# Eighteen block products of the gated maximum computed as fifteen, over tiles of 384 tokens

## The chip, the cores and the metric

One core of one Trainium2 chip runs one program: TensorE (PE, with its weight loads as PEld), VectorE (DVE), ScalarE (ACT), GpSimd (POOL) and SyncE (SP), which issues every DMA of this kernel. The metric is the device time of one execution in microseconds, the median of three runs.

## The reference

`q`, `k`, `v`, `a_re`, `a_im` of shape (4, 8, 768, 48) go through a complex-gated linear attention. Its output is reshaped to `x`, 3072 tokens by 384, and two feed-forward layers follow:

```
h = x @ w_in                                  # 384 -> 2048
x = elu(h) @ w_out                            # 2048 -> 384
h = max(max(x @ w1, x @ w2), x @ w3)          # 384 -> 768, three times
out = h @ w_fin                               # 768 -> 384
```

Everything is float32. The kernel computes each matrix product as three `fp32r` products: each operand is split into a rounded high part and the rest (low), and high*high, high*low and low*high are added up in PSUM.

## The kernel before

Tokens are processed transposed: features lie on the 128 partitions, tokens along the free dimension. A chunk is `T` = 512 columns (4 batches x 128 positions), and there are `NT` = 6 of them.

**First part** (to about 601 us). Attention and the first layer run together. For each of 96 hidden chunks `g`, TensorE makes `first(g)` (9 matmuls of 512 columns; in the first 16 chunks 18 of 256 columns, since the first token chunk is cut into two halves) and, two chunks later, `second(g - 2)`. Between them, ScalarE, VectorE (`elu_g`) and ScalarE make the ELU and its high part, and GpSimd its low part (`low_g`). Attention pieces are put between the chunks by a table of positions (`AT`). In the last 16 chunks there is no attention left: the three weights w1, w2, w3 are loaded (`war`) and split (`w123_low`), and the result of the first layer, which was stored to DRAM (`store_x2`), is loaded back (`load_x2`) and split for its first chunk.

**Second part** (from 601.23 us). For each chunk `i` and each of `C2` = 6 groups of 128 hidden features `c`, `chunk(i, c)` makes three sums, one for each weight, each of 3 feature blocks x 3 split products = 9 matmuls of 128x128 by 128x512, into three PSUM banks (two sets of three alternate, `of_set`). ScalarE copies the first sum to `hm` (`copy_first`), VectorE takes the maximum with the second and the third (two `tt` with `ALU.max`), ScalarE makes the high part `hh` and GpSimd the low part `hl`. After six groups, and one group of the next chunk, the last product with `wfh`/`wfl` follows: 3 output blocks x 6 x 3 = 54 matmuls of 512 columns. ScalarE copies each block out (`osb`), and SP stores it. In all the second part has 36 x 27 = 972 matmuls for w1, w2, w3 and 6 x 54 = 324 for the last product.

The order on each engine is the program's order. A wait stands in front of the instruction that needs it, and everything behind it on that engine waits too. All matmuls pass through one helper, line 1243; two-operand VectorE instructions through line 947, ScalarE activations through line 704, GpSimd's low parts through line 593.

Of the kernel before, what the change touches and what calls it, by code (L numbers as in the profile page):

```python
# [18 lines left out]
def build(nc, q, k, v, a_re, a_im, w_in, w_out, w1, w2, w3, w_fin, out):  # L19
    P = 128  # L20
# [89 lines left out]
    GR = 3  # L110
    LNEXP = "natural_log_exp_and_others"

    ctx = ExitStack()
    with ctx:
# [6 lines left out]
        x2_rows = nc.dram_tensor("x2_rows", (NT, P, KC, T), f32, kind="Internal").ap()  # L121
# [14 lines left out]
        xh = sb("xh", [P, 2, KC, T], f32r)  # L136
# [7 lines left out]
        xl = sb("xl", [P, 2, KC, T], f32r)  # L144
# [30 lines left out]
        s1 = ExitStack()  # L175
        ar = sb("ar", [P, PAIR, W], f32, s1)
# [23 lines left out]
        s3 = ExitStack()  # L200
        wah = sb("wah", [P, 3, KC, F2], f32r, s3)
        tmp = ExitStack()
        war = sb("war", [P, 3, KC, F2], f32, tmp)
        tmp.close()
        wal = sb("wal", [P, 3, KC, F2], f32r, s3)
        x2r = sb("x2r", [P, 2, KC, T], f32, s3)
        s3.close()
        s2.close()
        hm = sb("hm", [P, 2, T])
        hh = sb("hh", [P, C2, T], f32r)  # L210
        hl = sb("hl", [P, C2, T], f32r)
        osb = sb("osb", [P, 2, T])
        wfh = sb("wfh", [P, C2, DM], f32r)
        tmp = ExitStack()
        wfr = sb("wfr", [P, C2, DM], f32, tmp)
        tmp.close()
        wfl = sb("wfl", [P, C2, DM], f32r)

# [17 lines left out]
        l_wa, l_wf = sem("w123_loaded"), sem("w_fin_loaded")  # L236
# [22 lines left out]
        l_x2 = [sem("x2_loaded0"), sem("x2_loaded1")]  # L259
        wahi, wal_v, wal_p = sem("w123_high"), sem("w123_low_dve"), sem("w123_low_pool")  # L260
        wfhi, wflo = sem("w_fin_high"), sem("w_fin_low")
        xhi, xlo = sem("x2_high"), sem("x2_low")
        p123, p1c, mx1, mx2 = sem("three_products"), sem("first_copied"), sem("max_of_two"), sem("max_of_three")
# [152 lines left out]
        def of_set(n):  # L416
            return (5, 6, 7) if n % 2 == 0 else (2, 0, 1)

        @block.sync
        def _(sp):
# [75 lines left out]
            def store_x2(i):  # L498
                sp.wait_ge(x2a, 2 * (i + 2))
                sp.wait_ge(x2v, i + 2)  # L500
                sp.dma_start(x2_rows[i], x2s[:, i % 2, :, :]).then_inc(s_x2, 16)
# [42 lines left out]

            for x in range(FIRST_POS, LAST_POS):
                attention(x)

            emptied(sp, "y", 2 * NU - 1)
            for n, w in enumerate((w1, w2, w3)):
                sp.dma_start(war[:, n, :, :], w).then_inc(l_wa, 16)  # L550

            def load_x2(i):
                sp.wait_ge(s_x2, 16 * (i + 1))
                if i >= 2:
                    sp.wait_ge(xlo, KC * (i - 1))
                sp.dma_start(x2r[:, i % 2, :, :], x2_rows[i]).then_inc(l_x2[i % 2], 16)

            load_x2(0)
            load_x2(1)
            store_x2(NT - 2)  # L560
            sp.wait_ge(down, NG)
            sp.dma_start(wfr[:, :, :], w_fin).then_inc(l_wf, 16)
            store_x2(NT - 1)
            for i in range(NT):
                if i + 2 < NT:
                    load_x2(i + 2)
                for kk in range(KC):
                    n = KC * i + kk
                    sp.wait_ge(fev, n + 1)
                    sp.dma_start(out[i, kk], osb[:, n % 2, :]).then_inc(o_s[n % 2], 16)  # L570
            for z in range(2):
                sp.wait_ge(o_s[z], 16 * (NT * KC // 2))
# [4 lines left out]
        def _(pool):  # L577
# [93 lines left out]
            for g in range(NG):  # L671
                for x in after(2 * g):
                    attention(x)
                low_g(g)
                for x in after(2 * g + 1):
                    attention(x)
                s = g - (NG - C1)
                if s in (6, 8, 10, 12):
                    w123_low(s - 5)
                if s in (13, 14, 15):  # L680
                    x2_low(0, s - 13)

            pool.wait_ge(wfhi, 1)
            low(wfl[:, :, :], wfr[:, :, :], wfh[:, :, :]).then_inc(wflo, 1)

            def hidden_low(i, c):
                n = C2 * i + c
                pool.wait_ge(hhi, n + 1)
                if i >= 1:
                    pool.wait_ge(fin, KC * i)  # L690
                low(hl[:, c, :], hm[:, n % 2, :], hh[:, c, :]).then_inc(hlo, 1)

            for i in range(NT):
                for c in range(C2):
                    hidden_low(i, c)
                    if 1 <= c <= KC and i + 1 < NT:
                        x2_low(i + 1, c - 1)
# [4 lines left out]
        def _(act):  # L702
# [140 lines left out]
            def w123_high(n):  # L843
                act.wait_ge(l_wa, 48)
                func(wah[:, n // KC, n % KC, :], war[:, n // KC, n % KC, :], ACT.Copy).then_inc(wahi, 1)
# [37 lines left out]
            for g in range(NG + AHEAD):  # L883
# [11 lines left out]
                s = g - (NG - C1) - 5  # L895
                if 0 <= s < 3 * KC:
                    w123_high(s)
# [4 lines left out]
            def copy_first(i, c):  # L902
                n = C2 * i + c
                act.wait_ge(p123, 3 * n + 1)
                if n >= 2:
                    act.wait_ge(hlo, n - 1)
                func(hm[:, n % 2, :], bank[of_set(n)[0]][:, :], ACT.Copy).then_inc(p1c, 1)

            def high_h(i, c):
                act.wait_ge(mx2, C2 * i + c + 1)  # L910
                if i >= 1:
                    act.wait_ge(fin, KC * i)
                func(hh[:, c, :], hm[:, (C2 * i + c) % 2, :], ACT.Copy).then_inc(hhi, 1)

            copy_first(0, 0)
            high_h(0, 0)
            act.wait_ge(l_wf, 16)
            func(wfh[:, :, :], wfr[:, :, :], ACT.Copy).then_inc(wfhi, 1)
            for i in range(NT):
                for c in range(1, C2):  # L920
                    copy_first(i, c)
                    high_h(i, c)
                if i + 1 < NT:
                    copy_first(i + 1, 0)
                for kk in range(KC):
                    n = KC * i + kk
                    act.wait_ge(fin, n + 1)
                    if n >= 2:
                        act.wait_ge(o_s[n % 2], 16 * (n // 2))
                    func(osb[:, n % 2, :], bank[3 + n % 2][:, :], ACT.Copy).then_inc(fev, 1)  # L930
                if i + 1 < NT:
                    high_h(i + 1, 0)
# [4 lines left out]
        def _(dve):  # L937
# [194 lines left out]
            def w123_low(n):  # L1132
                dve.wait_ge(wahi, n + 1)
                tt(wal[:, n // KC, n % KC, :], war[:, n // KC, n % KC, :], wah[:, n // KC, n % KC, :].bitcast(f32),
                   ALU.subtract).then_inc(wal_v, 1)

            def x2_high(i, kk):
                dve.wait_ge(l_x2[i % 2], 16 * (i // 2 + 1))
                if i < 2:
                    dve.wait_ge(up, C1 * (NT - 1 + i))  # L1140
                else:
                    dve.wait_ge(p123, 3 * C2 * (i - 1))
                nc.vector.tensor_copy(xh[:, i % 2, kk, :], x2r[:, i % 2, kk, :]).then_inc(xhi, 1)
# [65 lines left out]
            for g in range(NG + AHEAD):  # L1209
# [10 lines left out]
                if s in (5, 7, 9, 11, 13):  # L1220
                    w123_low(s - 5)
                if s in (12, 13, 14):
                    x2_high(0, s - 12)

            x2_copy(TILES - 1, 1)
            for i in range(NT):
                for c in range(C2):
                    n = C2 * i + c
                    dve.wait_ge(p1c, n + 1)
                    dve.wait_ge(p123, 3 * n + 2)  # L1230
                    tt(hm[:, n % 2, :], bank[of_set(n)[1]][:, :], hm[:, n % 2, :], ALU.max).then_inc(mx1, 1)
                    dve.wait_ge(mx1, n + 1)
                    dve.wait_ge(p123, 3 * n + 3)
                    tt(hm[:, n % 2, :], bank[of_set(n)[2]][:, :], hm[:, n % 2, :], ALU.max).then_inc(mx2, 1)
                    if 1 <= c <= KC and i + 1 < NT:
                        x2_high(i + 1, c - 1)
# [4 lines left out]
        def _(pe):  # L1241
# [142 lines left out]
            def chunk(i, c):  # L1384
                n = C2 * i + c
                cols = slice(c * P, (c + 1) * P)
                if c == 0:
                    pe.wait_ge(xlo, KC * (i + 1))
# [77 lines left out]
```

## Time and profile before

| | |
|---|---|
| median of 3 runs | 899.99 us (899.89 to 900.01) |
| span of the profiled execution | 898.3 us |
| first part, to the first matmul with `wah` | 601.2 us |
| second part, to the start of the last copy | 293.8 us |
| last copy and store | 3.3 us |
| busy over the span: PE, DVE, ACT, POOL | 93%, 47%, 54%, 35% |

A row of the timeline is: start in us, duration in us, engine, line, operation, output<-inputs with shapes, count; in brackets the idle time of the engine before it and what ended that. A matmul's duration overlaps that of the next, so its pace is read from the distance of two starts. The profiled execution's time outside its span is taken as the difference of the median and the span, 1.7 us.

### The profile page before, as it was taken

To read this page: it belongs to the slowest core of one execution; us is meant where nothing else is said; L and a number is where in the kernel's file an instruction comes from. 1 tells how busy PE (TensorE), PEld (TensorE's weight loads), DVE (VectorE), ACT (ScalarE), POOL (GpSimd) and SP (SyncE) were. 2 spreads that over 40 slices of the span, in tenths; PEclk is the share of its full clock that TensorE was granted. 3 is DMA by queue.
4 is the path that set the end of the run, shared out by engine and by line. 5 is a ranking of instruction groups with operands and counts; after the bars stand their busy time and mean duration, and the time that the engine had idled before them with its cause. 6 is when DMAs were issued, how large, how long until landed. Compare 5 with 4: busy or idle time off the path is not lost.

```text
span 898.3 us, 14185 instructions
## 1 busy us (share of the span) xinstructions
PE 834.2 (93%) x5584; PEld 712.9 (79%) x5584; DVE 425.3 (47%) x628; ACT 488.2 (54%) x731; POOL 318.1 (35%) x254
## 2 busy tenths in 40 slices
PE   0168989899999999999999999999999999999998
PEld 0158979888888888888888888888888888888886
DVE  6679795857475747574757422333112121202120
ACT  7778778586868686868686535643121121112111
POOL 1064643534343434343434323555122131313021
PEclk9998999999999999999999999999999999999999
DMA  7684353453435352534352533011010202000000
GB/s 301 167 220 127 94 177 92 144 159 111 140 93 161 108 144 90 165 104 134 100 168 66 161 119 147 0 49 75 13 59 0 71 1 71 0 36 1 24 13 35
DMA packets 70146, 88.43 MB, mean 98 GB/s; under 512 B 15296, under 2 KB 52672, under 8 KB 69568
## 3 DMA queue, kind: packets, MB, share of 16 engines
q1 hardware_dynamic: 70080, 87.53, 31.8%
q8 instruction: 44, 0.72, 0.4%
q14 instruction: 22, 0.18, 0.1%
HBM read 59.13 MB, written 28.39 MB: 97 GB/s over the span
## 4 chain that ended last, share of the span: by engine, by line
PE 85%; issue 4%; ACT 4%; POOL 3%; DVE 3%; DMA 1%; SPq 0%; DVEq 0%; ACTq 0%; POOLq 0%
PE bank L1243 83%; ACT t L704 2%; POOL gl L593 1%; PE bank L1258 1%; DMA ai<-in_a_im 1%; DVE t L944 1%; POOL wol L593 1%; POOL t L590 1%; DVE t L947 1%; DVE sc L947 0%; ACT L707 0%; ACT cs L704 0%; ACT woh L704 0%; ACT sn L704 0%; ACT xh L704 0%
## 5 line engine op out<-in xcount | busy, mean ns | idle before, releaser
L593 POOL TENSOR_TENSOR gl<-ge,gh 128x512 fp32r<-128x512 f32 x96 | 131.5, 1373 | 246.1 <-ACT gh L704 246.1
L947 DVE TENSOR_TENSOR hm<-bank,hm 128x512 f32<-128x512 f32 x72 | 49.8, 692 | 225.0 <-PE bank L1243 223.2
L1243 PE MATMUL bank<-gh,woh 128*128 128x512 f32 (+1 forms) x336 | 125.1, 372 | 1.2 <-POOL gl L593 1.2
L1243 PE MATMUL bank<-xh,wah 128*128 128x512 f32 x324 | 126.0, 389 | 0.0
L1243 PE MATMUL bank<-xl,wah 128*128 128x512 f32 x324 | 126.0, 389 | 0.0
L1243 PE MATMUL bank<-xh,wal 128*128 128x512 f32 x324 | 126.0, 389 | 0.0
L1243 PE MATMUL bank<-xh,wih 128*128 128x512 f32 (+1 forms) x336 | 123.5, 368 | 2.6 <-DVE ge L944 1.3
L1243 PE MATMUL bank<-xh,wil 128*128 128x512 f32 (+1 forms) x336 | 121.2, 361 | 0.0
L1243 PE MATMUL bank<-xl,wih 128*128 128x512 f32 (+1 forms) x336 | 121.1, 361 | 0.0
L1243 PE MATMUL bank<-gl,woh 128*128 128x512 f32 (+1 forms) x336 | 121.0, 360 | 0.0
L1243 PE MATMUL bank<-gh,wol 128*128 128x512 f32 (+1 forms) x336 | 120.9, 360 | 0.0
L593 POOL TENSOR_TENSOR hl<-hm,hh 128x512 fp32r<-128x512 f32 x36 | 46.5, 1292 | 204.3 <-ACT hh L704 204.3
L944 DVE SCALAR_TENSOR_TENSOR ge<-ge,bank 128x512 f32<-128x512 f32 x96 | 65.8, 686 | 104.8 <-ACT ge L704 104.0
L704 ACT ACTIVATE ge<-bank 128x512 f32<-128x512 f32 x96 | 57.0, 594 | 85.5 <-PE bank L1243 82.5
L704 ACT ACTIVATE t<-t 128x768 f32<-128x768 f32 (+1 forms) x117 | 91.8, 790 | 10.7 <-DVE t L947 3.2
L704 ACT ACTIVATE hh<-hm 128x512 fp32r<-128x512 f32 x36 | 22.7, 631 | 129.2 <-DVE hm L947 129.2
L1243 PE MATMUL bank<-qt,kt 96*128 96x128 f32 x384 | 50.5, 288 | 41.4 <-DMA kt<-k_cols 36.2
L704 ACT ACTIVATE gh<-ge 128x512 fp32r<-128x512 f32 x96 | 60.1, 626 | 43.0 <-DVE ge L944 23.2
L1243 PEld LDWEIGHTS bank<-qt,kt 96*128 96x128 f32 x384 | 49.3, 203 | 42.9 <-issue 41.7
L1243 PEld LDWEIGHTS bank<-gh,woh 128*128 128x128 f32 x336 | 63.7, 190 | 14.8 <-issue 4.5
L1243 PEld LDWEIGHTS bank<-xh,wih 128*128 128x128 f32 x336 | 64.1, 191 | 12.4 <-issue 2.1
L1243 PEld LDWEIGHTS bank<-xh,wil 128*128 128x128 f32 x336 | 64.0, 190 | 9.5
(86 smaller groups left out, 1524.5 us busy)
## 6 DMA issues: line engine op xcount, KB each, us to landing
q_cols<-qp SPq DMA_DIRECT2D x24, 384.0 KB, 2.8
k_cols<-kp SPq DMA_DIRECT2D x24, 384.0 KB, 3.5
qt<-q_cols SPq DMA_DIRECT2D x24, 384.0 KB, 4.2
kt<-k_cols SPq DMA_DIRECT2D x24, 384.0 KB, 3.7
vv<-in_v SPq DMA_DIRECT2D x12, 448.0 KB, 5.3
qd<-in_q SPq DMA_DIRECT2D x12, 384.0 KB, 5.1
kd<-in_k SPq DMA_DIRECT2D x12, 384.0 KB, 6.3
x_rows<-x2s SPq DMA_DIRECT2D x6, 768.0 KB, 5.4
```

The costliest lines, as they stand in the source:

```text
L590: return nc.gpsimd.tensor_tensor(dst, a, b, op)
L593: return nc.gpsimd.tensor_tensor(dst, whole, high.bitcast(f32), ALU.subtract)
L704: return nc.scalar.activation(dst, src, f, **kw)
L944: return nc.vector.scalar_tensor_tensor(out=dst, in0=a, scalar=s, in1=b, op0=op0, op1=op1)
L947: return nc.vector.tensor_tensor(dst, a, b, op)
L1243: return nc.tensor.matmul(dst, lhsT, rhs, start=start, stop=stop)
L1258: last = nc.tensor.transpose(dst[:, h * D2:(h + 1) * D2], kt[:, n % 2, HB * z + h, :], ident[0:D2, 0:D2])
```

## The change

The 3072 tokens are now four pairs `p` of 2 x 384 tokens. For each pair and each hidden group `c` (together `n` = 6p + c, 24 in all), the 3 weights x 3 feature blocks x 2 token halves would need 18 block products. They are replaced by 15 products of a sum of weight blocks with a sum of token blocks. Each of the 15 is one `three(...)`: 3 matmuls of 384 columns. The last product has 6 x 6 x 3 matmuls of 384 columns a pair.

A product is no longer summed alone: six products (4, 13, 10, 11, 1, 7) follow each other into one bank (role B2), five (8, 2, 3, 5, 12) into another (B1), two (9, 0) into a third (E), and 6 and 14 have banks of their own (G, F). Between two products into one bank the sum so far must be read: by one of five ScalarE copies (`COPY_AT`) or by one of thirteen VectorE joins (`SUB_AT`; ten read PSUM; the maxima `m35`, `h1` and `h0` read two SBUF tiles). `READ` says which read a product waits for, `RELEASE` which join gives up a bank. The positions give the order on each engine: a hidden group begins every `PERIOD` = 30 positions, and its products lie from 0 to 52, so that those of two groups alternate.

```diff
+    HT = 384
+    NP = NT * T // (2 * HT)
+    STARTS = {4: "B2", 8: "B1", 6: "G", 14: "F", 9: "E"}
+    READ = {13: "a0", 10: "a1", 11: "c3", 1: "r", 7: "c0", 2: "b0", 3: "c5", 5: "b2", 12: "u", 0: "e0"}
+    RELEASE = {"G": "q", "F": "p", "B2": "v", "B1": "c4", "E": "c1"}
+    ORD = (8, 4, 6, 13, 14, 2, 9, 10, 3, 11, 5, 0, 1, 12, 7)
+    PERIOD = 30
+    PAIR_POS = 5 * PERIOD + 68
+    PRODUCT_AT = {8: 0, 4: 4, 6: 6, 13: 12, 14: 18, 2: 24, 9: 26, 10: 28, 3: 32, 11: 38, 5: 40, 0: 44, 1: 46, 12: 50, 7: 52}
+    COPY_AT = {"b0": 5, "a0": 9, "a1": 17, "e0": 31, "b2": 37}
+    SUB_AT = {"q": 20, "p": 24, "c5": 29, "c3": 33, "m35": 36, "r": 43, "u": 45, "c1": 49, "c0": 51, "h1": 52, "c4": 55, "v": 58, "h0": 60}
+    HIGH_AT = {"hh1": 54, "hh0": 63}
+    LOW_AT = {"hl1": 58, "hl0": 67}
+    FINAL_EARLY = {5 * PERIOD + 32: 0, 5 * PERIOD + 38: 1, 5 * PERIOD + 52: 2}
 ...
+            def product(n, m):          # TensorE
+                p, c = divmod(n, C2)
+                role = ROLE[m]
+                if m in STARTS:
+                    bank_given_up(pe, turn_of(n, role) - 8)
 ...
+                elif READ[m] in COPY_AT:
+                    pe.wait_ge(cop, cop_at[READ[m], n])
+                else:
+                    pe.wait_ge(sub, sub_at[READ[m], n])
 ...
+                three(bank_of(n, role), high, low_, y_high(m), y_low(m), m in STARTS, True, m not in STARTS).then_inc(made, 1)
 ...
+            for p in range(NP):         # TensorE
+                for x in range(PAIR_POS):
+                    if x in FINAL_EARLY:
+                        final(p, 0, FINAL_EARLY[x])
+                    for m in ORD:
+                        if due(x, PRODUCT_AT[m]) is not None:
+                            product(C2 * p + due(x, PRODUCT_AT[m]), m)
 ...
+            for p in range(NP):         # VectorE
+                for x in range(PAIR_POS):
 ...
+                    if due(x, SUB_AT["c0"]) is not None:
+                        n = C2 * p + due(x, SUB_AT["c0"])
+                        joined(n, "u")
+                        join(temp(n, "e0"), product(n, 1), temp(n, "e0"), ALU.subtract)
+                    if due(x, SUB_AT["c1"]) is not None:
+                        n = C2 * p + due(x, SUB_AT["c1"])
+                        joined(n, "r")
+                        join(temp(n, "b2"), temp(n, "b2"), product(n, 0), ALU.add)
 ...
+                    if p == 0 and x % 2 == 1 and 1 <= x < 1 + 2 * 8:
+                        w_low(1, 7 + x // 2)
+                    if p == 0 and x % 3 == 2 and 20 <= x < 20 + 3 * 13:
+                        w_sum(2, (x - 20) // 3)
+                    if p == 0 and x % 6 == 3 and 63 <= x < 63 + 6 * 8:
+                        w_low(2, 2 * ((x - 63) // 6))
+                if p + 1 < NP:
+                    for m in Y_ORDER:
+                        x_sum(p + 1, m)
+                    for j in range(NM):
+                        x_sum_low(p + 1, j)
```

The sums of weights (13 VectorE instructions of 128x256 for each of three parts of the hidden groups, `w_sum`) and their splits (15 copies on ScalarE, `w_high`; 15 subtractions, `w_low`) replace the plain splits of w1, w2, w3. The first part's worth is done within the last 16 chunks of the first part, with the first pair's token sums (`x_sum`, 12 of 128x384) and splits; so is most of the second part's. The rest of it, and the third part, lie in the first pair's loop (29 VectorE instructions; on GpSimd 7 low parts and 6 of `wfl`, which was one instruction). For each later pair, 12 sums and 15 low parts (`x_sum`, `x_sum_low`) stand behind the joins of the pair before. The result of the first layer is stored as `x2_cols` (rows by feature) and loaded in six DMAs of 128x384 a pair; the weights come in 9 + 9 DMAs. `hid_a`, `hid_b` take the place of `hh`, `hl`; the output is stored in blocks of 384 columns. At the start of a pair, ScalarE's order is copies `b0`, `a0`, ...; at the start of the second part they stand behind `x2_copy` (two copies of 128x512) and one `x_sum_high`.

## Rows read from the trace of the kernel before

**Rows 1.** The page, busy time, share of span, instructions of each engine.

```profile
PE 834.2 (93%) x5584; PEld 712.9 (79%) x5584; DVE 425.3 (47%) x628; ACT 488.2 (54%) x731; POOL 318.1 (35%) x254
```

**Rows 2.** The chain that ended last: start, us, what; its last long piece.

```profile
599.03 296.15 PE bank L1243 x1305
```

**Rows 3.** Windows: us, then busy time (count) by engine, granted clock, DMA share, GB/s.

```profile
601.20:895.00 293.80, 293.80 (x1297) 243.06 (x1295) 57.25 (x88) 56.92 (x92) 70.34 (x52) 1.00 0.10 33
895.00:898.30 3.30, 0.17 (x1) 0.00 (x0) 0.00 (x0) 0.60 (x1) 0.00 (x0) 0.88 0.21 79
```

**Rows 4.** Timeline of TensorE: matmuls of 256 columns, 19 from first to last.

```profile
138.94 0.28 PE L1243 MATMUL bank<-gh,woh 128*128 128x256 f32 x1
...
141.10 0.28 PE L1243 MATMUL bank<-xh,wih 128*128 128x256 f32 x1
```

**Rows 5.** Groups by shape: weight loads of the second part; maxima.

```profile
L1243 PEld LDWEIGHTS bank<-xh,wah 128*128 128x128 f32 x324 | 60.8, 188 | 12.6
L947 DVE TENSOR_TENSOR hm<-bank,hm 128x512 f32<-128x512 f32 x72 | 49.8, 692 | 225.0 <-PE bank L1243 223.2 <-ACT hm L704 1.9
```

**Rows 6.** Timeline: a sum's last matmul, and its reader on ScalarE, on VectorE.

```profile
603.06 0.39 PE L1243 MATMUL bank<-xh,wal 128*128 128x512 f32 x1
603.48 0.60 ACT L704 ACTIVATE hm<-bank 128x512 f32<-128x512 f32 x1 [0.96 <-PE bank L1243]
...
605.10 0.39 PE L1243 MATMUL bank<-xh,wal 128*128 128x512 f32 x1
605.59 0.69 DVE L947 TENSOR_TENSOR hm<-bank,hm 128x512 f32<-128x512 f32 x1 [3.47 <-PE bank L1243]
```

**Rows 7.** Timeline of VectorE: 384-column instructions in a row.

```profile
15.80 0.55 DVE L944 SCALAR_TENSOR_TENSOR t<-t 128x384 f32<-128x384 f32 x1
16.41 0.56 DVE L944 SCALAR_TENSOR_TENSOR t<-ar,t 128x384 f32<-128x384 f32 x1
...
57.50 0.54 DVE L947 TENSOR_TENSOR qp<-qd,cs 128x384 f32<-128x384 f32 x1
...
58.90 0.54 DVE L947 TENSOR_TENSOR kp<-kd,sn 128x384 f32<-128x384 f32 x1
...
97.27 0.54 DVE L947 TENSOR_TENSOR xl<-bank,xh 128x384 fp32r<-128x384 f32 x1
97.74 0.60 DVE L1091 COPY st<-bank 96x448 f32<-96x448 f32 x1
```

**Rows 8.** Timeline: a matmul that waited for GpSimd, and the next.

```profile
98.64 2.78 POOL L593 TENSOR_TENSOR gl<-ge,gh 128x512 fp32r<-128x512 f32 x1
101.48 0.38 PE L1243 MATMUL bank<-gh,woh 128*128 128x256 f32 x1 [1.15 <-POOL gl L593]
101.70 0.28 PE L1243 MATMUL bank<-gl,woh 128*128 128x256 f32 x1
```

**Rows 9.** ScalarE: copies from SBUF, from PSUM (groups); the last two `x2_copy` (timeline).

```profile
L704 ACT ACTIVATE hh<-hm 128x512 fp32r<-128x512 f32 x36 | 22.7, 631 | 129.2 <-DVE hm L947 129.2
L704 ACT ACTIVATE kr<-bank 128x384 f32<-128x384 f32 x40 | 17.4, 480 | 4.8 <-PE bank L1258 4.8
601.43 1.09 ACT L704 ACTIVATE x2s<-bank 128x512 f32<-128x512 f32 x2 [3.82 <-PE bank L1243]
```

**Rows 10.** Timeline: VectorE with two SBUF operands beside GpSimd; a GpSimd instruction of 384 columns.

```profile
102.81 1.29 POOL L593 TENSOR_TENSOR gl<-ge,gh 128x512 fp32r<-128x512 f32 x1
103.49 1.03 DVE L947 TENSOR_TENSOR qp<-qd,cs 128x384 f32<-128x384 f32 x1 [3.19 <-ACT cs L704]
...
97.67 1.02 POOL L590 TENSOR_TENSOR kd<-kd,sn 128x384 f32<-128x384 f32 x1
```

**Rows 11.** Timeline of VectorE in the last 16 chunks.

```profile
579.93 0.69 DVE L944 SCALAR_TENSOR_TENSOR ge<-ge,bank 128x512 f32<-128x512 f32 x1 [3.39 <-ACT ge L704]
```

**Rows 12.** Timeline: the last matmul and the last copy.

```profile
894.78 0.39 PE L1243 MATMUL bank<-hh,wfl 128*128 128x512 f32 x1
895.20 0.60 ACT L704 ACTIVATE osb<-bank 128x512 f32<-128x512 f32 x1 [3.48 <-PE bank L1243]
```

More of the change, by code:

```diff
@@ L414, in pairs, with ranks @@
             return t.rearrange("p (j d) -> p j d", d=DP)
-        def of_set(n):
-            return (5, 6, 7) if n % 2 == 0 else (2, 0, 1)
+        def ranks(where):
+            order = sorted((PERIOD * c + pos, what, c) for what, pos in where.items() for c in range(C2))
+            return {(what, C2 * p + c): len(order) * p + k + 1 for p in range(NP) for k, (_, what, c) in enumerate(order)}
+        made_at, cop_at, sub_at = ranks(PRODUCT_AT), ranks(COPY_AT), ranks(SUB_AT)
+        hhi_at, hlo_at = ranks(HIGH_AT), ranks(LOW_AT)
@@ new lines, in due, with turn_of, turn_of_final, bank_of @@
+        def due(x, pos):
+            c, behind = divmod(x - pos, PERIOD)
+            return c if behind == 0 and 0 <= c < C2 else None
+        RING2 = (5, 6, 7, 0, 1, 2, 3, 4)
+        PER_PAIR = 5 * C2 + 2 * KC
+        def turn_of(n, role):
+            p, c = divmod(n, C2)
+            return PER_PAIR * p + 5 * c + ROLES.index(role)
+        def turn_of_final(p, j):
+            return PER_PAIR * p + 5 * C2 + j
+        def bank_of(n, role):
+            return bank[RING2[turn_of(n, role) % 8]][:, 0:HT]
@@ L899, in _ @@
+                if s == 16:
+                    x_sum_high(0, 12)
+                if s == 17:
+                    x_sum_high(0, 13)
             x2_copy(TILES - 1, 0)
             x2_copy(TILES - 1, 2)
[L902 to L932, printed above, removed]
+            x_sum_high(0, NM - 1)
@@ L1219, in _ @@
                 s = g - (NG - C1)
[L1220 to L1223, printed above, removed]
-            x2_copy(TILES - 1, 1)
[L1226 to L1236, printed above, removed]
+                if s in (3, 4):
+                    for k in range(7 * (s - 3), min(7 * (s - 2), 13)):
+                        w_sum(0, k)
@@ new lines, in final @@
+            def final(p, j, c):
+                t, kk = 1 - j // KC, j % KC
+                n = C2 * p + c
+                cols = slice(kk * P, (kk + 1) * P)
+                if c == 0:
+                    bank_given_up(pe, turn_of_final(p, j) - 8)
+                pe.wait_ge(hlo, hlo_at[f"hl{t}", n])
+                if p == 0 and j == 0:
+                    pe.wait_ge(wflo, c + 1)
+                last = three(bank_of_final(p, j), wfh[:, c, cols], wfl[:, c, cols], hid(c, t, 0), hid(c, t, 1),
+                             c == 0, c == C2 - 1)
+                if c == C2 - 1:
+                    last.then_inc(fin, 1)
```

649 lines of the change are left out of this document (514 added, 135 removed).

## The prediction

> **What bounds the kernel now.** I read the page first: PE is busy 93% of the span, the next engine 54% [rows 1]. The chain that ended last closes with one unbroken piece on TensorE from 599.03 us, 296.15 us long [rows 2]: in the second part nothing else is waited for. The window from 601.2 to 895.0 says the same, PE busy 293.80 of 293.80 us with 1297 matmuls, VectorE 57 us, ScalarE 57, GpSimd 70, granted clock 1.00, which is the 2.4 GHz level [rows 3]. So the second part lasts as long as its matmuls at their pace, 293.80 / 1297 = 0.2265 us for 512 columns. What comes before 601.2 us is hardly touched, and 3.3 us come after [rows 3]. What counts is how many matmuls there are, how fast narrower ones follow each other, and whether TensorE starts to wait, since the change ties its order to the readers of its banks.
>
> **The change part by part.**
>
> *Matmuls.* 972 + 324 of 512 columns go; 24 x 15 x 3 = 1080 and 4 x 108 = 432 of 384 columns come. No 384-column matmul is in the trace, but 256-column ones are: 18 steps in 2.16 us, 0.120 us each [rows 4]. Half-way between 0.120 and 0.2265 lies 0.1733 us. 1512 x 0.1733 = 262.0 us against 1296 x 0.2265 = 293.5: **31.5 us less** if TensorE never waits. The bounds of the pace are its neighbours' fixed cost: 0.160 + 0.0133 either way, so it is nearly sure unless the weight load binds. A weight load takes 0.188 us in the rows of the second part [rows 5], longer than 0.173, but the 256-column matmuls with the same 128x128 weights kept 0.120; so I take it as hidden. The Trainium skill (TensorE: Matmul & The Clock Gate, sections "LDWEIGHTS (loading the stationary operand)" and "The mechanism") has a load cost columns / 1.2 ns and overlap running matmuls only where the row group differs. By it, an estimate, 216 more loads of 107 ns would take 23 us of the gain back. The 256-column pace disagrees with it.
>
> *From a product to its reader and back.* With 512 columns ScalarE starts 0.42 us after a sum's last matmul starts, VectorE 0.49 [rows 6]; with 384 it is 0.05 less, so counted from a product's first of three matmuls (2 x 0.173 more) ScalarE starts at 0.72 and VectorE at 0.78. A VectorE instruction of 384 columns lasts 0.55, but the next starts 0.47 after it where it needs nothing of it, with a PSUM operand too, and 0.61 after it where it does [rows 7]. A matmul follows the end of what it waited for by 0.06 (98.64 + 2.78 = 101.42 to 101.48), and the one behind it comes 0.10 late, 0.22 instead of 0.12, since its weights were not there early [rows 8]. A step of TensorE, one product, is 3 x 0.1733 = 0.52.
>
> *The join c0 before product 7.* In positions, product 0 is at 44, 1 at 46, then 14 of the next group, 12 at 50, 7 at 52; 7 goes into the bank that `c0` must read first. VectorE's order is c1 (49), q of the next group (50), c0 (51). From the start of product 0: c1 at 0.78, q at 1.25, c0 at 1.72 (its own product would allow 0.52 + 0.78 = 1.30), ended at 2.27, seen by TensorE at 2.33. Product 7 is due at 4 x 0.52 = 2.08. So TensorE waits 0.25 + 0.10 = 0.35 us. The last group of a pair has no q behind it and an early piece of the last product ahead of 7, so it doesn't. 20 x 0.35 = **7.0 us**. Bounds: 0 (c1 and q done sooner) to 0.63 (three joins 0.61 apart: 2.00 + 0.55 + 0.06 - 2.08 + 0.10).
>
> *The other waits in the loop.* VectorE's 13 joins take 13 x 0.47 + 0.14 = 6.2 us of a period of 7.8 + 0.35. They come in a bunch: from c1 ten start at 0.47 distance, h0 the ninth, 3.74 after c1. `e0`'s copy takes a temporary that h0 has read; then ScalarE makes hh0, b0 and b2, and product 5 waits for b2: 0.55 + 0.04 + 0.38 + 0.42 + 0.38 + 0.48 + 0.06 = 2.31 us after h0 starts. (A 384-column copy from PSUM lasts 0.48, one from SBUF by the 512-column 0.63 and 0.60 some 0.04 more, and of two copies the second starts 0.11 before the first ends [rows 6, 9].) Product 5 is due 13 steps + 0.35 = 7.11 after product 0, b2 is seen at 0.78 + 3.74 + 2.31 = 6.83, and the weights want it some 0.2 ahead: it fits with 0.1 to spare. Product 3 behind c5 has 0.2. I take 0 for these; whatever delays VectorE's bunch by more shows at once.
>
> *Start of a pair.* Products 8, 4, 6, 13 follow at once there. Copy a0 (after b0) ends at 0.52 + 0.72 + 0.48 = 1.72, product 13 is due at 1.56: 0.22 + 0.10 = 0.32, three times 1.0. In the first pair ScalarE is at `x2_copy` until 602.52 [rows 9], then one split, b0 and a0: ended at 603.7, while 13 is due at 601.23 + 1.56 = 602.79: 1.05.
>
> *Extra work in the first pair.* 29 VectorE instructions of 256 columns, 0.33 each (0.47 less 128 columns at the 0.14 between 0.55 and 0.69 [rows 5, 7]), are 9.7 us beside 6 x 6.2 = 37.2: 46.9, against 46.8 of products. One stands between q and c0 of the first group: 0.33. The rest, with GpSimd's 13 extra instructions beside, I put at 2.5 (0 to 8, if all of it is on the path). From 1.0 + 1.05 + 0.33 + 2.5 come **4.9 us**.
>
> *Between pairs.* 27 sums and low parts are 27 x 0.47 = 12.7 us on VectorE behind h0, and TensorE has 18.7 us of the last product (108 x 0.1733) meanwhile. ScalarE's last three splits stand behind its fourth output copy, some 5 us before the next pair. Cost 0; without that cover it would be up to 12.7 x 3.
>
> *Last 16 chunks of the first part.* VectorE sits idle 3.39 us before each `elu_g` that nothing stands in front of [rows 11], one for every 18 x 0.2265 = 4.08. The sums put there ask for up to 3.1 us a chunk beside GpSimd's 1.3, so it lags by 1 to 1.5 for a while; an ELU may be 3.9 late before TensorE, two chunks ahead, notices. Cost 0 (0 to 3). SP issues 9 weight DMAs instead of 3 and 6 for tokens early: the first sum comes 15 us after them; 0. The first h1 waits for the last store of the first layer, issued a dozen us before it and on its way alone; 0, and its landing time past that if it is late.
>
> *End.* The last copy has 384 columns: 0.12 less [rows 9, 12].
>
> *Sum.* 601.2 + 262.0 + 7.0 + 4.9 = 875.1; 3.3 - 0.1 behind it: a span of 878.3 for the one of 898.3. The 1.7 us between the profiled span and the median of the runs, 899.99, I keep: **880.0 us**.
>
> **Rivals.**
> *No waits (16%).* The schedule hides c0 as well: 880.0 - 11.9 = 868.1. For it: VectorE is idle before c1, so a shorter latency than 0.78 would help directly. Against: q stands ahead of c0, whatever c1 does.
> *Joins at full distance (9%).* If each join costs 0.61, c0 costs 0.63 and h0 comes 8 x 0.14 = 1.1 later, b2 then 0.7 too late for product 5: 1.3 us a group, 26 + 4.9 us of waits, 899. For it: every join waits for a semaphore; against: instructions with such waits keep 0.47 [rows 7].
> *GpSimd locks out the maxima: slower (8%).* A VectorE instruction with two SBUF operands that meets a running GpSimd instruction waits until that has ended: 1.03 instead of 0.55, where 0.61 of it lay beside `gl` [rows 10]. h1 and h0 are such, both in the bunch, and hl1, hl0 last 1.02 each [rows 10]. Met in full both times, a group is 2.0 longer less 0.1 of spare: 24 x (0.35 + 1.9) + 4.9 = 59 us of waits, 927. It decides from waits of 31.5 / 24 = 1.3 us a group, that is 1.0 of lock. Against: hl1 starts 2.55 after c1 and ends at 3.57, h0 starts at 3.74; a margin of 0.17 only. The Trainium skill (SBUF — State Buffer, section "Who interferes with whom") gives the same rule, that whichever was issued first keeps the shared pair of ports.
> *Weight loads bind (2%).* At 0.188 a matmul: 1512 x 0.188 = 284.3, with some 6 us of waits 896. Against: the 256-column rows.
>
> **How the numbers follow.** The likeliest case (63%) is 872 to 888 by its own bounds: waits of 4 to 20 us. "No waits" adds the lower end, 868; towards joins at full distance the upper end is 893. Outside are the lock, the far end of the full distance, and a rest of 2%. A change of 0.2% (1.8 us) is what can be told from none: faster 0.88, the same 0.03 (part of the 899), slower 0.09.
>
> **What would show it.** In the second part: matmul starts 0.173 apart; gaps of some 0.3 us before product 7 (in the table of waits: PE for a VectorE join, 20 to 25 times) and one of 1 us for a ScalarE copy near 603; PE otherwise unbroken; `first(g)` and `second(g)` at their old times to 601.2. Wrong would be: a pace other than 0.173, a start of the second part later than 602, waits for joins over 1 us a group, or maxima of 1 us and more behind GpSimd.

## The result, and the profile after

The changed kernel takes **888.62 us** (median of four runs, 887.04 to 889.57) against 900.0 us in the same session (899.89 to 901.35): a ratio of 0.9872, 95% interval 0.9858 to 0.9886. The forecast was 880.0 us within 868 to 893, faster; the direction, the range and the likeliest case's mechanism hold, but 31.5 us of matmuls were taken out and only 11.4 us of time, and the likeliest case's own bounds, 872 to 888, are passed by 0.6.

The page's busy times (columns as in [rows 1]):

```profile
PE 813.6 (92%) x5800; PEld 731.6 (83%) x5800; DVE 610.1 (69%) x1030; ACT 552.7 (62%) x934; POOL 299.8 (34%) x256
```

PE is busy 20.6 us less, VectorE 184.8 us more. TensorE is no longer unbroken to the end. The windows of the second part and of the tail, as in [rows 3]:

```profile
604.05:883.49 279.44, 271.95 (x1513) 260.44 (x1511) 212.11 (x425) 113.69 (x260) 61.20 (x61) 1.00 0.10 33
883.49:886.50 3.01, 0.17 (x1) 0.00 (x0) 0.00 (x0) 0.49 (x1) 0.00 (x0) 1.00 0.18 65
```

The second part starts 2.85 us later than the 601.20 of [rows 3] and lasts 279.4 us for 293.8. 1512 matmuls at 0.1733 us are 262.0; some 17 us are gaps. The chain that ended last shows where they stand (start, us, what), the last of the first pair and then one whole pair:

```profile
655.13 25.93 PE bank L1705 x147
681.63 7.57 PE bank L1705 x42
690.31 7.05 PE bank L1705 x39
698.47 7.05 PE bank L1705 x39
706.64 7.05 PE bank L1705 x39
714.81 7.05 PE bank L1705 x39
722.97 25.93 PE bank L1705 x147
```

A group comes every 8.17 us (698.47 to 706.64), where its 45 matmuls at 0.1733 take 7.80. One such break in the timeline (TensorE, then VectorE):

```profile
706.22 0.34 PE L1705 MATMUL bank<-yh,z03l 128*128 128x384 f32 x1
706.64 0.44 PE L1705 MATMUL bank<-yh,z03h 128*128 128x384 f32 x1
706.92 0.34 PE L1705 MATMUL bank<-yl,z03h 128*128 128x384 f32 x1
```
```profile
705.10 0.56 DVE L1176 TENSOR_TENSOR tm<-tm,bank 128x384 f32<-128x384 f32 x1 [0.54 <-PE bank L1705]
705.57 1.01 DVE L1176 TENSOR_TENSOR tm<-bank,tm 128x384 f32<-128x384 f32 x2
706.50 0.55 DVE L1176 TENSOR_TENSOR had<-tm 128x384 f32<-128x384 f32 x1
```

`c1` starts at 705.10, `q` and `c0` behind it in 1.01 us and end at 706.58; product 7 starts at 706.64, 0.42 after the matmul before it for 0.173, and its second matmul 0.28 later for 0.173. That is 0.25 + 0.10, as forecast. The four pairs as windows (each from the wait at product 13 of a pair to the next; the first row starts nine matmuls earlier):

```profile
604.05:681.63 77.58, 71.46 (x389) 66.50 (x387) 67.13 (x137) 37.19 (x89) 24.46 (x25) 1.00 0.12 40
681.63:749.47 67.84, 67.37 (x378) 65.11 (x378) 52.85 (x105) 27.98 (x63) 12.30 (x12) 1.00 0.11 36
749.47:817.37 67.90, 67.42 (x378) 65.20 (x378) 52.85 (x105) 27.98 (x63) 12.30 (x12) 1.00 0.11 36
817.37:885.20 67.83, 65.86 (x369) 63.63 (x369) 39.28 (x78) 21.03 (x46) 12.14 (x12) 1.00 0.05 18
```

The first pair takes 77.58 - 9 x 0.1733 = 76.0, 8.2 more than the next. Two kinds of wait stand in it. One is TensorE behind a join that VectorE made late between its extra instructions. The longest (two groups of these instructions on VectorE, then TensorE):

```profile
606.26 2.77 DVE L1176 TENSOR_TENSOR z03l<-z03r,z03h 128x256 fp32r<-128x256 f32 x8
609.40 0.75 DVE L1176 TENSOR_TENSOR z45r<-z45r,wr 128x256 f32<-128x256 f32 x2
611.48 0.44 PE L1705 MATMUL bank<-yh,z03h 128*128 128x384 f32 x1 [1.14 <-DVE tm L1176]
```

The other is `h0`, a maximum of two SBUF tiles, beside one of GpSimd's 13 extra instructions. It is long three times in the first pair (630.63, 639.97 and 648.71; GpSimd, VectorE and the copy `e0` behind `h0` of the first):

```profile
630.33 1.01 POOL L776 TENSOR_TENSOR wfl<-wfr,wfh 128x384 fp32r<-128x384 f32 x1
630.63 1.12 DVE L1176 TENSOR_TENSOR had<-tm 128x384 f32<-128x384 f32 x1
631.84 0.49 ACT L878 ACTIVATE tm<-bank 128x384 f32<-128x384 f32 x1 [2.10 <-DVE had L1176]
```

In the first part, TensorE waits for a load of `v` that SP issued at 469.85, behind the store of x and all six early token loads (SP's queue, then TensorE), and for `gl` of one of the last ELUs (third fence):

```profile
464.72 0.53 SPq L672 DMA_DIRECT2D x_cols<-x2s  x1
465.30 4.39 SPq L720 DMA_DIRECT2D xr<-x_cols  x6
469.85 0.33 SPq L625 DMA_DIRECT2D vv<-in_v  x1
```
```profile
476.66 0.42 PE L1705 MATMUL bank<-sc,vv 128*32 128x128 f32 x8 [1.27 <-DMA vv<-in_v]
```
```profile
601.88 0.50 PE L1705 MATMUL bank<-gh,woh 128*128 128x512 f32 x1 [1.07 <-POOL gl L776]
```

### The profile page after: what moved, and what is told of

Read it like the earlier page. It is cut to its first block, busy times and chain, and to the rows that moved or that the text cites. A ratio compares the mean times of both kernels' runs of the same rounds, so it can differ in the third digit from the quotient of the medians.

```text
span 886.5 us, 15842 instructions
## 1 busy us (share of the span) xinstructions
PE 813.6 (92%) x5800; PEld 731.6 (83%) x5800; DVE 610.1 (69%) x1030; ACT 552.7 (62%) x934; POOL 299.8 (34%) x256
## 4 chain that ended last, share of the span: by engine, by line
PE 71%; ACT 8%; issue 7%; DVE 7%; POOL 3%; DMA 2%; SPq 1%; DVEq 0%; ACTq 0%; POOLq 0%
PE bank L1705 70%; ACT t L878 3%; DVE tm L1176 2%; POOL gl L776 2%; ACT ge L878 1%; DMA ai<-in_a_im 1%; PE bank L1720 1%; DVE t L1173 1%; POOL wol L776 1%; POOL t L773 1%; DMA vv<-in_v 1%; DVE t L1176 1%; ACT L881 1%; ACT tm L878 1%; ACT gh L878 1%
## 5 line engine op out<-in xcount | busy, mean ns | idle before, releaser
L776 POOL TENSOR_TENSOR gl<-ge,gh 128x512 fp32r<-128x512 f32 x96 | 134.1, 1400 | 255.5 <-ACT gh L878 255.3
L878 ACT ACTIVATE tm<-bank 128x384 f32<-128x384 f32 x120 | 55.4, 492 | 74.3 <-PE bank L1705 56.6
L1705 PE MATMUL bank<-yh,z03h 128*128 128x384 f32 x240 | 83.3, 347 | 6.9 <-DVE tm L1176 2.8
L776 POOL TENSOR_TENSOR hid_a<-had,hid_a 128x384 fp32r<-128x384 f32 x32 | 32.5, 1017 | 166.2 <-ACT hid_a L878 166.2
L1176 DVE TENSOR_TENSOR tm<-bank,tm 128x384 f32<-128x384 f32 x144 | 76.0, 552 | 16.9 <-ACT tm L878 14.7
L1705 PE MATMUL bank<-yh,z03l 128*128 128x384 f32 x240 | 80.5, 335 | 0.0
L1705 PE MATMUL bank<-yl,z03h 128*128 128x384 f32 x240 | 80.4, 335 | 0.0
L1176 DVE TENSOR_TENSOR tm<-tm,bank 128x384 f32<-128x384 f32 x96 | 52.8, 550 | 31.8 <-PE bank L1705 16.1
```

Of the source, the lines that this page charges most:

```text
L776: return nc.gpsimd.tensor_tensor(dst, whole, high.bitcast(f32), ALU.subtract)
L878: return nc.scalar.activation(dst, src, f, **kw)
L1176: return nc.vector.tensor_tensor(dst, a, b, op)
L1705: return nc.tensor.matmul(dst, lhsT, rhs, start=start, stop=stop, skip_group_check=onto)
```

## The experiments

Each ran in three rounds beside the kernel before, which gave 898.2 to 902.0 us there. "Gaps" are what the distance of two matmul starts has over 0.1733 us, summed where that is over 0.08, from the start of the second part to its end in the profiled execution; the changed kernel has 16.6 us, 10.0 in the first pair and 2.2 in each other.

**1. `q` behind `c0`.** Takes away the join ahead of `c0`.

```diff
-    SUB_AT = {"q": 20,
+    SUB_AT = {"q": 23,
```

> The join q of the next group is moved from between c1 and c0 to behind h1 (position 23 for 20); nothing else. The theory that c0 is late because q stands ahead of it: c0 starts 1.30 us after product 0 for 1.72, ends 0.2 before product 7 is due, and the gaps of 0.36 us before product 7 (20 of them) go: a pair of the second part takes 66.1 us for 67.9, the whole 881 to 883 us for 888.6. The rival, that the 0.36 us is a fixed price of adding onto a bank that was just read, whatever stands ahead of c0: 888.6 as before.

Measured: 886.74 us (885.87 to 887.01), ratio 0.9856 [0.9841, 0.9871]. Missed. The wait ahead of product 7 is gone, but two others came into each group (weight loads that start late):

```profile
706.70 0.19 PEld L1705 LDWEIGHTS bank<-yh,z03h 128*128 128x128 f32 x1 [0.27 <-DVE tm L1176]
708.93 0.19 PEld L1705 LDWEIGHTS bank<-yh,z03h 128*128 128x128 f32 x1 [0.17 <-ACT tm L878]
```

The first is product 3 behind `c5`, the second product 5 behind the copy `b2`. Their 0.1 to 0.2 us of room had been made by the stall itself: with product 7 on time, products 3 and 5 are due 0.35 earlier, and VectorE's bunch of joins is not. A later pair is even 0.3 us longer than before the edit (68.11 for 67.84):

```profile
679.10:747.21 68.11, 68.04 (x379) 65.26 (x379) 53.48 (x105) 27.99 (x63) 12.32 (x12) 1.00 0.11 36
```

So in the loop the edit gained nothing. The profiled time is 1.7 us lower: 1.4 in the first pair and 1.1 by an earlier start of the second part, which the edit does not touch, less 0.8 in the other pairs.

**2. `h1` ahead of `c0`.** One more join ahead of `c0`.

```diff
-    "c1": 49, "c0": 51, "h1": 52,
+    "c1": 49, "c0": 53, "h1": 52,
```

> The other way round: h1 is put ahead of c0 as well (order c1, q, h1, c0). By the theory each join ahead of c0 costs 0.47 us: gaps before product 7 of about 0.83 us for 0.36, 20 times, 9.4 us more: 898 us. By the rival of a fixed price: 888.6. If TensorE's wait were set by the end of the whole bunch of joins, which is as long as before: also 888.6.

Measured: 896.0 us (894.51 to 896.93), 0.9959 [0.9944, 0.9974]; gaps 24.9 us. The wait of each group grew from 0.36 to 0.82:

```profile
706.80 0.44 PE L1705 MATMUL bank<-yh,z03h 128*128 128x384 f32 x1 [0.55 <-DVE tm L1176]
```

One join of 0.47 us ahead of `c0` costs 0.47 a group, and in pairs 1 to 3 it is paid in full, in the last group too: 2.7 us a pair. So the wait is VectorE's order, and neither a fixed price nor the end of the whole bunch. The first pair's gaps stayed (10.1 for 10.0), so the time rose by 7.4 us and not by the 9.4 expected.

**3. GpSimd beside `h0`.** In pairs 1 to 3, one more 384-column instruction of GpSimd behind `hl1` (its output is not used).

```diff
...
                 low(hid(n % C2, t, 1), hid_raw(n % C2, t), hid(n % C2, t, 0)).then_inc(hlo, 1)
+                if t == 1 and n >= C2:
+                    pool.wait_ge(extra, n - C2)
+                    low(yh[:, 0, :], wfl[:, 0, :].bitcast(f32), wfh[:, 0, :]).then_inc(extra, 1)
```

> In pairs 1 to 3 GpSimd makes one more low part of 128x384 (of other data, into an unused place) right behind hl1, so that it runs from about 0.2 us before h0 to 0.8 us after h0's start. If a VectorE instruction with two SBUF operands waits for a running GpSimd instruction, h0 takes 1.3 us for 0.55, and the copies e0, b0, b2 and product 5 behind it come 0.8 later with 0.1 to spare: 0.7 to 0.9 us a group, five groups in each of three pairs, 10 to 13 us: 899 to 902. If GpSimd's work beside the joins is free: 888.6.

Measured: 897.55 us (896.11 to 898.62), 0.9972 [0.9961, 0.9983]; gaps 25.4 us. The way was as expected, the size 9 us for 10 to 13. GpSimd, `h0`, and product 5 behind the copy `b2`:

```profile
702.23 1.01 POOL L776 TENSOR_TENSOR yh<-wfl,wfh 128x384 fp32r<-128x384 f32 x1
```
```profile
702.52 1.14 DVE L1179 TENSOR_TENSOR had<-tm 128x384 f32<-128x384 f32 x1
```
```profile
705.47 0.44 PE L1708 MATMUL bank<-yh,z03h 128*128 128x384 f32 x1 [0.28 <-ACT tm L881]
```

`h0` takes 1.14 us for 0.55 and TensorE stalls 0.55 to 0.58 a group at product 5. So the mechanism of the third rival is real, and the margin of 0.17 us that kept it away in the forecast measured 0.26 in the changed kernel (`hl1` ended at 700.53, `h0` started at 700.79). The Trainium skill (SBUF — State Buffer, section "Who interferes with whom") has this as an exclusive lock of the ports that the two engines share; this trace agrees: `h0` ends 0.42 us behind the end of the GpSimd instruction (703.66 and 703.24), and takes 1.14 us for 0.55.

**4. Token loads 20 positions later.**

```diff
-                if x == LAST_POS - 24:
+                if x == LAST_POS - 4:
```

> Edit: in the last stretch of the first part, the second part's first six token loads are issued at LAST_POS-4 instead of LAST_POS-24, nothing else. Theory (the load of v stands behind these six loads and TensorE waits 1.3 us for it at 470 us): that wait goes, the exponential-linear steps run about 1.3 us earlier from there on, the second part starts near 602.7 us instead of 604.05, and the time is about 887.3 us against 888.6. Rival (the wait is a chance of that one profiled execution): 888 to 889 us, no change.

Measured: 886.58 us (885.92 to 887.16), 0.985 [0.9834, 0.9867]. The wait for `v`, 0.77 to 1.42 us in the seven profiles with the early loads, is in none of the four with the later ones. SP issues `v` 0.7 us behind the store of x, not 5.1:

```profile
463.35 0.52 SPq L672 DMA_DIRECT2D x_cols<-x2s  x1
464.04 0.65 SPq L625 DMA_DIRECT2D vv<-in_v  x1
```

The second part starts at 601.36, 2.7 us earlier, but most of that is not the edit's: in these eleven profiles SP issues that store anywhere from 462.5 to 466.2 us. Counted from the store, the second part starts 138.9 to 139.5 us later with the early loads and 138.0 to 138.3 with the later ones (runs 4, 7, 8 and 10). So the early loads cost some 1.0 us. The medians differ by 2.0; the rest of that is not shown to be theirs.

**5. GpSimd's extra instructions behind `hl0`.**

```diff
+    AFTER_HL0 = {68: (0, 1, 2), 98: (3, 4, 5), 128: (6, 7, 8), 158: (9, 10, 11), 188: (12,)}
...
-                    if p == 0 and x % 6 == 4 and 70 <= x < 70 + 6 * 7:
-                        w_low_pool(2, 2 * ((x - 70) // 6) + 1)
-                    if p == 0 and x % 16 == 8 and 72 <= x < 72 + 16 * C2:
-                        w_fin_low((x - 72) // 16)
+                    for k in AFTER_HL0.get(x, ()) if p == 0 else ():
+                        if k < 7:
+                            w_low_pool(2, 2 * k + 1)
+                        else:
+                            w_fin_low(k - 7)
```

> In the first pair GpSimd's 13 extra low parts (7 of the weights' sums, 6 of w_fin) are put behind hl0 instead of around hl1, where VectorE reads two SBUF operands only once in some 4 us. If the first pair's waits of 0.5 to 1.3 us for a ScalarE copy come from h0 standing behind a GpSimd instruction, these go: the first pair takes 73 us for 75.8, the whole 885.5 to 887. If they come from VectorE's own 29 extra instructions: no more than 0.5 us less.

Measured: 885.7 us (884.64 to 887.02), 0.9844 [0.9827, 0.986]; gaps 15.3 us. The three long `h0` are short again,

```profile
630.42 0.54 DVE L1178 TENSOR_TENSOR had<-tm 128x384 f32<-128x384 f32 x1
639.46 0.55 DVE L1178 TENSOR_TENSOR had<-tm 128x384 f32<-128x384 f32 x1
647.64 0.55 DVE L1178 TENSOR_TENSOR had<-tm 128x384 f32<-128x384 f32 x1
```

and the waits of 0.55 behind ScalarE at 643 and 652 us are gone. The first pair is 1.5 us shorter, not the 2.8 expected. Its waits at products 8 and 3 behind VectorE's joins stay (3.6 us in sum for 3.5), and these joins stand among VectorE's own 29 extra instructions.

**6. Joins in another order.** `c0` ahead of `q`, the maximum `h1` and its high and low part (`hh1`, `hl1`) late.

```diff
...
-    SUB_AT = {"q": 20, "p": 24, "c5": 29, "c3": 33, "m35": 36, "r": 43, "u": 45, "c1": 49, "c0": 51, "h1": 52, "c4": 55, "v": 58, "h0": 60}
-    HIGH_AT = {"hh1": 54, "hh0": 63}
-    LOW_AT = {"hl1": 58, "hl0": 67}
+    SUB_AT = {"q": 22, "p": 29, "c5": 27, "c3": 31, "m35": 33, "r": 43, "u": 45, "c1": 49, "c0": 51, "h1": 62, "c4": 53, "v": 55, "h0": 58}
+    HIGH_AT = {"hh1": 70, "hh0": 63}
+    LOW_AT = {"hl1": 75, "hl0": 67}
```

> Edit: the same 29 joins a group, put into another order and spread over the group's products by other due numbers (c1, c0, q, c4, v, c5, h0, p, c3, h1, m35, r, u), the pair start moved with them; no instruction is added or removed. Theory (each group's 0.36 us stall before product 7 comes of VectorE's bunch of dependent joins between c1 and c0, not of VectorE's total): the stalls before product 7 go and none takes their place, group period 7.80 us instead of 8.17, a pair 66 instead of 67.9 us, time 881 to 882 us. Rival (VectorE's total, or a fixed price of every 15 products, sets the period): the stall moves to another product as it did when q alone was moved, period 8.1 to 8.2 us, time 886 to 888.6 us.

Measured: 886.55 us (885.95 to 889.27), 0.9854 [0.9834, 0.9873]. Missed in the time, though half of the theory holds: in pairs 1 to 3 no gap is left inside the first five groups, but the last group got two (VectorE, GpSimd, TensorE):

```profile
727.34 1.37 DVE L1176 TENSOR_TENSOR tm<-tm 128x384 f32<-128x384 f32 x1
```
```profile
726.97 2.60 POOL L776 TENSOR_TENSOR hid_b<-hbd,hid_b 128x384 fp32r<-128x384 f32 x2 [5.22 <-ACT hid_b L878]
```
```profile
729.23 0.44 PE L1705 MATMUL bank<-yh,z45h 128*128 128x384 f32 x1 [0.30 <-DVE tm L1176]
...
736.00 0.62 PE L1705 MATMUL bank<-hid_b,wfh 128*128 128x384 f32 x2 [0.74 <-POOL hid_b L776]
```

`m35` now met GpSimd in five groups of a pair (1.37 us each), which in the last group made `r` late for product 1; and `hl1`, made last, was the part that the last product asks for first. A pair took 67.67 us, 0.2 less than before the edit.

**7. High parts spread.** ScalarE's fifteen high parts over five chunks (3, 3, 3, 2, 4) for three, with the later token loads.

```diff
-                if s in (13, 14, 15):
-                    for j in range(5 * (s - 13), 5 * (s - 12)):
+                if 12 <= s <= 16:
+                    for j in range((0, 3, 6, 9, 11)[s - 12], (3, 6, 9, 11, NM)[s - 12]):
                         w_high(1, j)
```

> Edit: in the first part's last chunks ScalarE's high parts of the second weights are spread over five chunks (3,3,3,2,4) instead of three with five each, and the token loads are issued at LAST_POS-4 as in the run before. Theory (ScalarE and VectorE run late in those chunks and hold up the last steps ahead of the second part by about 1 us, besides the 1.3 us of the load of v): the second part starts at 601.8 to 602.5 us instead of 604.05, time about 886.3 us. Rival (the late start is the change's own extra preparation wherever it stands): start stays above 603.5 us, time 888 to 889 us.

Measured: 886.6 us (885.83 to 887.78), 0.9849 [0.9835, 0.9864], start at 602.16. Both came out as expected, but run 4 has them by the later loads alone, and the wait for `gl` is still there, 1.32 us for 1.07. So giving these high parts more chunks does not take it away, and its cause stays open.

**8. All together, sums ahead of the joins.** The order of run 6, later token loads and spread high parts; of the first pair's extra work, eight low parts go to the end of the first part and eight sums to the pair's very start, GpSimd's go behind `hl1`, and ScalarE's last copies of x2 behind its first `b0` and `a0`.

```diff
...
+    SUMS_AT = (1, 2, 3, 4, 5, 6, 7, 8, 37, 38, 39, 40, 41)
+    LOWS_AT = (66, 68, 70, 76, 96, 98, 100, 106)
...
```

> Edit: the reordered joins and the spread high parts together, GpSimd's thirteen extra low parts of the first pair put behind hl1, and the first pair's block sums and low parts of the weights moved partly into the first part and otherwise spread over more chunks. Theory (all of what the changed kernel lies above the sum are waits for VectorE's order, each to be had back by itself): joins -6.5, first part -2.3, the first pair -4 to -5 us: 874 to 878 us, with under 4 us of gaps in the second part. Rival (in the first pair VectorE's own amount of work is the bound, wherever it stands): joins and first part alone, 879 to 881 us, with gaps of 5 us or more left in the first pair.

Measured: 888.59 us (887.32 to 888.84), 0.9868 [0.9853, 0.9882]. Missed. VectorE entered the second part with a queue of ten low parts; the eight sums followed, to 610.88, and the first join waited behind both:

```profile
603.69 3.44 DVE L1180 TENSOR_TENSOR z03l<-z03r,z03h 128x256 fp32r<-128x256 f32 x10
```
```profile
611.87 0.44 PE L1708 MATMUL bank<-yh,z03h 128*128 128x384 f32 x1 [2.82 <-DVE tm L1180]
```

Work moved ahead of a queue that is late already comes back as one long wait. It cost more than the wait itself: behind this pause of 2.82 us, and again behind one of 2.15 us at 636.54, eleven and nine matmuls stood 0.32 us apart for 0.173. TensorE's clock had fallen to the lower of its two levels, 1.2 GHz (the window with TensorE's busy time, then granted clock, DMA share, GB/s):

```profile
613.00:616.20 3.20, 3.20 (x12) 0.53 0.91 300
```

That is some 3 us of this run's 16.6 of gaps. So run 8 does not show what its order of work is worth by itself.

**9. Joins in the order of need.** From the two misses: `p` behind `h0`, so that `c5` and `h0` keep their time; `h1` early, for the last product; `hh0` behind `b2` and `a0`, so that `hl0` runs behind `m35`.

```diff
...
-    SUB_AT = {"q": 20, "p": 24, "c5": 29, "c3": 33, "m35": 36, "r": 43, "u": 45, "c1": 49, "c0": 51, "h1": 52, "c4": 55, "v": 58, "h0": 60}
-    HIGH_AT = {"hh1": 54, "hh0": 63}
-    LOW_AT = {"hl1": 58, "hl0": 67}
+    SUB_AT = {"q": 24, "p": 29, "c5": 26, "c3": 31, "m35": 33, "r": 43, "u": 45, "c1": 49, "c0": 51, "h1": 52, "c4": 53, "v": 55, "h0": 58}
+    HIGH_AT = {"hh1": 54, "hh0": 70}
+    LOW_AT = {"hl1": 58, "hl0": 72}
```

> Edit: the changed kernel with its 29 joins and copies a group in the order in which somebody needs them (VectorE: c1, c0, h1, c4, q, v, c5, h0, p, c3, m35, r, u; ScalarE makes hh0 behind b2 and a0, so that GpSimd's hl0 runs behind m35), no instruction added or removed. Theory (the bound is the order inside VectorE's bunch): counted from product 0, c0 ends 1.85 us later and c5 4.30, ahead of products 7 and 3 (2.08 and 4.68), and b2 is copied by 6.1 for product 5 at 6.76: no stall in the groups inside a pair, group period 7.80 us, a pair 66.0 to 66.3 us instead of 67.87, time 880.5 to 882.5 us. Rival (VectorE's total or a fixed price of a group is the bound, as the moved stalls of the two other orders suggest): one stall of 0.2 to 0.5 us a group somewhere else, 885 to 888.6 us.

Measured: **882.44 us** (881.08 to 883.75), 0.9796 [0.9779, 0.9812]; gaps 10.2 us, of which 0.44 in each later pair. Its first two pairs as windows, and a group's joins:

```profile
605.46:682.07 76.61, 71.87 (x388) 66.30 (x386) 69.54 (x137) 37.18 (x89) 24.18 (x25) 1.00 0.12 41
682.07:748.31 66.24, 66.18 (x379) 65.65 (x379) 53.31 (x105) 28.16 (x63) 12.36 (x12) 1.00 0.11 37
```
```profile
704.90 0.55 DVE L1176 TENSOR_TENSOR tm<-tm,bank 128x384 f32<-128x384 f32 x1 [0.54 <-PE bank L1705]
705.42 0.56 DVE L1176 TENSOR_TENSOR tm<-bank,tm 128x384 f32<-128x384 f32 x1
705.89 0.55 DVE L1176 TENSOR_TENSOR had<-tm 128x384 f32<-128x384 f32 x1
706.39 1.49 DVE L1176 TENSOR_TENSOR tm<-bank,tm 128x384 f32<-128x384 f32 x3
```

`c0` starts 0.52 behind `c1`, not 0.94, and no product of these groups waits. A later pair takes 66.24 us for 67.84, with the same instructions: the bound of the changed kernel's loop is neither VectorE's total nor a price of each group, but the order of its joins.

**10. The whole schedule by need.** Run 9's order, run 4's loads, GpSimd's extras behind `hl0`, VectorE's behind `m35` and `u`, ScalarE's high parts at other positions and its last copies of x2 behind its first `b0` and `a0`.

```diff
...
+    AFTER_HL0 = {73: (7,), 103: (0, 1, 2), 133: (3, 4, 5), 163: (6, 8), 193: (9, 10, 11, 12)}
+    SUMS_AT = (34, 36, 38, 40, 42, 46, 47, 66, 68, 70, 96, 98, 100)
+    HIGHS_AT = (84, 86, 88, 90, 92, 94, 102, 105, 108, 111, 114, 117, 120, 123, 126)
+    LOWS_AT = (106, 107, 126, 128, 136, 137, 155, 156)
...
```

> Edit: the order of the run before, the tokens' loads issued at LAST_POS-4, and in the first pair each extra instruction in a place where its engine has room (VectorE's thirteen block sums and eight low parts behind m35 and u of a group, GpSimd's thirteen behind hl0, ScalarE's last copies of x2 behind its first two copies). Theory (first part, first pair and order add up, each with its own cause): start of the second part near 602 us, first pair with 3 to 5 us of stalls instead of 10, the rest as in the run before: 873.5 to 876.5 us. Rival (in the first pair VectorE's amount of work is the bound): the first pair keeps 7 us or more, 878 to 881 us.

Measured: **876.21 us** (874.43 to 878.2), 0.9732 [0.9714, 0.975], faster than both kernels; gaps 5.7 us. Its first two pairs:

```profile
600.54:672.74 72.20, 69.96 (x389) 66.59 (x387) 67.42 (x137) 37.30 (x89) 24.78 (x25) 1.00 0.13 43
672.74:738.97 66.23, 66.17 (x378) 65.64 (x379) 53.33 (x105) 28.17 (x63) 12.38 (x12) 1.00 0.11 37
```

The first pair fell from 77.58 to 72.20 us with as many VectorE instructions (137), so its amount of work was not the bound. The edits came together here, so what each is worth in the first pair is not shown.

## Why the prediction was right, and where it was 8 us short

The profiled execution took 888.25 us, 8.25 over the forecast. The mechanism of the loop was right, two terms that were put at little or nothing were too small, and hardly anything cancelled. The median lies above the likeliest case's own 872 to 888; it is inside the stated range by the room that was left towards "joins at full distance", a rival that did not happen, and that is luck. Two of the forecast's own signs of being wrong appeared: the second part starts after 602, and in the first pair a wait for a join went over 1 us and three maxima stood behind GpSimd for over 1 us. By the forecast's steps:

- **Matmuls: right.** A group's 45 matmuls take 8.17 less 0.36, that is 0.1736 each for the 0.1733 forecast, and the weight load stays hidden though each one's record is 0.188 long:

```profile
L1705 PEld LDWEIGHTS bank<-yl,z03h 128*128 128x128 f32 x240 | 45.1, 188 | 0.0
```

  The rival that loads bind is out. The Trainium skill's rule on loads (TensorE: Matmul & The Clock Gate, sections "LDWEIGHTS (loading the stationary operand)" and "The mechanism"), by which the forecast had an estimate of 23 us given back, does not show here.
- **The join `c0` before product 7: right**, 0.36 for 0.35, in five groups of six; the period 8.17 for 7.8 + 0.35.
- **Start of a pair: right**, 0.33 for 0.32, and 1.03 for 1.05 in the first (at 606.56, behind ScalarE's copy).
- **The other waits, put at 0: held** but for 0.10 us a pair (product 5 of the last group), yet the spare was misread as slack. Run 1 shows that `c5` and `b2` had it only through the stall at product 7, so that taking out that stall alone gives nothing in pairs 1 to 3.
- **Extra work in the first pair: mis-sized.** The forecast had 0.73 for its later start, 0.33 and 2.5 over a later pair, 3.6 in all; it was 8.2, so **4.6 us** short. GpSimd's part was about 1.5 us: in run 5 the first pair is that much shorter (the median lies 2.9 lower, but medians also hold the differences ahead of the second part that run 4 shows). VectorE's part is the larger: its instructions were dropped between joins that somebody waited for, 3.5 us at products 8 and 3 alone. The forecast's bound of 8 held this, its value of 2.5 did not; it had compared VectorE's total with the time of the products (46.9 against 46.8; 29 x 0.33 is 9.6 and not 9.7, so the two are equal) instead of asking what stands ahead of each join.
- **The first part, put at 0 (0 to 3) for its last 16 chunks and at 0 for the loads: mis-sized by 2.8 us.** The forecast did name the early token loads among what SP issues, but asked only when their reader comes, not what stands behind them in SP's queue. The load of `v` stands there: TensorE waited 1.27 us for it, and run 4 gives some 1.0 of that back. Another 1.07 is the wait for `gl`, which is in all eleven profiles and not in that of the kernel before; its cause is open. The rest, some 0.5, lies ahead of the load of `v`, where executions differ by up to 3.7 us (run 4).
- **Pairs 1 to 3:** 67.84 to 67.90 for 67.6 worked out, some 0.3 each, of which 0.10 is the wait just named.
- **End:** 3.01 for 3.2.

2.8 + 4.6 + 4 x 0.27 - 0.2 = 8.3, which is the difference. As to the rivals: "no waits" was not the kernel given, as the forecast had said because `q` stands ahead of `c0`; run 9 shows that another order of the same joins nearly allows it in pairs 1 to 3 (0.44 us of gaps each). "Joins at full distance" is out (`q` and `c0` in 1.01 us). "GpSimd locks out the maxima" did not happen in the first five groups of pairs 1 to 3, happened three times in the first pair (1.12 to 1.13 us), and happens in the loop with one instruction more (run 3: 9 us). The last `h0` of each pair met GpSimd too (0.92 us), and no wait of TensorE follows from it.

Still open are the wait of 1.1 us for `gl` near the end of the first part, which is there in run 10 too, and the last 5.7 us of gaps in run 10.

## What to carry to other kernels

When matmuls are traded for joins that TensorE waits for, list for each join when its operand is there and when its reader is due, in the order of the engine's program, before pricing anything: here the same instructions in another order were worth 6 us of 888, and run 10's moves in the first pair and ahead of it another 6 (4.4 of them in the first pair, by the profiles). A small spare behind a stall is part of the stall; take the stall out of the due times as well before calling the next wait hidden. A transfer that is issued early is priced by what stands behind it in its queue, not only by when it is read.

## What the runs showed of the hardware

- A VectorE instruction of two SBUF operands beside GpSimd took 1.12 to 1.14 us for 0.55 (the changed kernel, run 3), and 1.37 between two GpSimd instructions (run 6); the joins of one PSUM and one SBUF operand kept 0.54 to 0.56, 80 of the changed kernel's 240 beside GpSimd. It goes both ways: in run 6, GpSimd's pair took 2.60 for 2 x 1.02.
- A matmul that had to wait was followed by its next after 0.28 us, for 0.173: each stall costs 0.10 us more than the wait itself, at 384 columns as at the 256 of [rows 8].
- A load issued behind six others of 192 KB and a store reached its reader 6.8 us after its issue (469.85 to 476.66); the median of these loads in the changed kernel's page is 5.1.
- TensorE's granted clock stayed at 1.00 (2.4 GHz) through the second part in the other profiles, where no pause was over 1.3 us. In run 8 it fell to the 1.2 GHz level behind pauses of 2.82 and 2.15 us, with 384-column matmuls 0.32 us apart for 0.173, and came back while TensorE worked without a pause.
